# A fused attention and two feed-forward layers: block sums of the last weights made a stage earlier and kept in DRAM

### Which function is being tuned?

```python
x = np.ascontiguousarray(attn_out.transpose(0, 2, 1, 3)).reshape(B * S, H * D)   # 2304 x 512
h = x @ w1_in                      # 512 -> 2048
x = (h * (1.0 / (1.0 + np.exp(-h)))) @ w1_out      # 2048 -> 512
h = x @ w2_in                      # 512 -> 2048
r = np.maximum(h, 0.0)
return (s * (r * r) + b) @ w2_out  # 2048 -> 512
```

### What was edited?

- The four block sums of every pair of `w2_out` are made in the upward steps 6 to 16, in sixteen halves of 128 columns (`half_sum`): each half is loaded, summed by VectorE and stored to a DRAM tensor. In steps 10 to 14 there are two halves a step, otherwise one. Loading a pair later brings its sums from DRAM, so no sums of `w2_out` are left at the end.
- The sums of groups 1 and 2 of `g2` are made in steps 20 and 21, into places of their own; loads of groups 1 and 2 come in steps 18 and 19. Stores of the last two steps and the work on their results go behind the first groups.
- In the last downward tile, the last group (`i` = 6, 7) is run product by product, not row pair by row pair, and one product gets another PSUM bank. The products' order becomes 1, 2, 6, 7, 5, 3, 4.
- The adds of each output tile are put in another order; the last tile's output is stored in four quarters, not two halves.

```diff
-DORDER = [1, 2, 6, 5, 3, 7, 4]
+DORDER = [1, 2, 6, 7, 5, 3, 4]
...
-W_SUMS_AT.update({(i + 10, "c"): i for i in range(PAIRS, PAIRS + 5)})
 W_RAW_HIGH_AT = {(i - 3, "d"): i for i in range(3, PAIRS)}
-W_RAW_HIGH_AT.update({(i + 10, "c"): i for i in range(PAIRS, PAIRS + 5)})
-W_SUM_HIGH_AT = {(n, "d"): i for (n, _), i in W_SUMS_AT.items()}
-W_RAW_LOW_AT = {(n + 1, "b"): i for (n, _), i in W_SUMS_AT.items()}
-W_SUM_LOW_AT = {(n + 1, "c"): i for (n, _), i in W_SUMS_AT.items()}
+W_SUM_HIGH_AT = {(i - 3, "d"): i for i in range(3, PAIRS)}
+W_RAW_LOW_AT = {(i - 2, "b"): i for i in range(3, PAIRS)}
+W_SUM_LOW_AT = {(i - 2, "c"): i for i in range(3, PAIRS)}
+IN_STEPS = 5
+for _k in range(PAIRS, PAIRS + IN_STEPS):
+    W_RAW_HIGH_AT[_k + 10, "c"] = W_SUM_HIGH_AT[_k + 10, "d"] = _k
+    W_RAW_LOW_AT[_k + 10, "c"] = W_SUM_LOW_AT[_k + 11, "b"] = _k
+W_HALF_AT = [(n, "c") for n in range(6, 10)]
+W_HALF_AT += [(n, place) for n in range(10, 15) for place in "bc"] + [(15, "c"), (16, "c")]
+G_SUMS_AT = {(17, "c"): 0, (20, "c"): 1, (21, "c"): 2}
+G_HIGH_AT = {(17, "d"): 0, (23, "c"): 1}
+G_RAW_LOW_AT, G_SUM_LOW_AT = {(18, "b"): 0, (23, "c"): 1}, {(18, "c"): 0, (23, "c"): 1}
...
+        half_in = place("w2_half", REST - 1024, [P, 2, 2, P])
+        half_sums = place("w2_half_sums", REST + 1024, [P, 4, P])
+        early = {1: place("g2_early_1", REST - 1024, [P, 4, GROUP, P]),
+                 2: place("g2_early_2", REST + 36864, [P, 4, GROUP, P])}
...
+        def own_bank(m, k):
+            return m == ND - 1 and k == 5
         def acc(m, r):
             k = DORDER.index(r)
+            if own_bank(m, k):
+                return acc_banks[(m + 1) % 2][0][:, 0:DH]
             return acc_banks[m % 2][k // 2][:, k % 2 * DH:(k % 2 + 1) * DH]
...
+        def sums_of(g):
+            return early[g][:] if g in early else gs_f[g % GSLOTS][:, 3:SEVEN, 1]
+        def slot_free(eng, g):
+            if g == 1:
+                eng.wait_ge(p1_done, STEPS)
+            elif g == 2:
+                eng.wait_ge(p6_done, STEPS)
+            elif g == 3:
+                eng.wait_ge(p4_done, STEPS)
+            elif g:
+                eng.wait_ge(*groups_used(g - GSLOTS))
...
-                    if k >= 2:
+                    if k >= PAIRS:
+                        sp.wait_ge(half_stored, 16 * 2 * (i + 1))
+                    elif k >= 2:
...
+                        blocks = [block_of(0, 0), block_of(1, 0), block_of(1, 1),
+                                  w_sums_d[i].rearrange("p (m k) -> p m k", m=4)]
+                        targets = [wc_f[i][:, m, 1] for m in range(3)] + [wc_f[i][:, 3:SEVEN, 1]]
                     for target, block in zip(targets, blocks):
                         sp.dma_start(target, block).then_inc(loaded, 16)
+                def load_half(h):
+                    i, part = divmod(h, 2)
+                    if h == 0:
+                        sp.wait_ge(w2_summed, 4 * PAIRS)
+                    else:
+                        sp.wait_ge(half_summed, 4 * h)
+                    for n in range(2):
+                        sp.dma_start(half_in[:, n], w_out_v[1][2 * i + n].rearrange("p (d k) -> p d k", d=2)[
+                            :, :, part * P:(part + 1) * P]).then_inc(half_loaded, 16)
+                def store_half(h):
+                    i, part = divmod(h, 2)
+                    sp.wait_ge(half_summed, 4 * h + 4)
+                    sp.dma_start(w_sums_d[i].rearrange("p (m k) -> p m k", m=4)[:, :, part * P:(part + 1) * P],
+                                 half_sums[:]).then_inc(half_stored, 16)
...
+                def store_last(done, half, dh):
+                    m, columns = ND - 1, slice(dh * DH, (dh + 1) * DH)
+                    sp.wait_ge(y_step, Y_STEPS * m + done)
+                    sp.dma_start(out_v[2 * m + half][:, columns], o_sb[:, m % 2, half, columns]).then_inc(out_stored[half], 16)
...
+                def halves(n, place):
+                    for h, at in enumerate(W_HALF_AT):
+                        if at == (n, place):
+                            store_half(h)
+                            if h + 1 < len(W_HALF_AT):
+                                load_half(h + 1)
+                for k in range(PAIRS - 3):
                     load_factors(k)
                 store_x2(N1 - 1)
-                load_factors(PAIRS - 2)
                 for n in range(STEPS):
+                    if 1 <= n <= 3:
+                        load_factors(PAIRS - 4 + n)
                     if n == 1:
                         load_x2(1)
-                    if n == 2:
-                        load_factors(PAIRS - 1)
-                    if n in [t * PAIRS + 2 for t in range(1, NU - 1)]:
-                        load_x2(n // PAIRS + 1)
-                    if 0 <= n - 2:
+                    if n == PAIRS + 2:
+                        load_x2(2)
+                    if 2 <= n < STEPS:
                         store_odd(n - 2)
-                    if 0 <= n - 1:
+                    halves(n, "b")
+                    if n == 17:
+                        load_group(0)
+                    if n >= 1:
                         store_even(n - 1)
-                    if n == STEPS - PAIRS + 1:
-                        load_group(0)
+                    if n == 5:
+                        load_half(0)
+                    halves(n, "c")
+                    if n in (18, 19):
+                        load_group(n - 17)
                     if n > STEPS - PAIRS:
                         load_factors(n - 1 - STEPS + 2 * PAIRS)
-                    if n == STEPS - 2:
-                        load_group(1)
-                load_group(2)
+                load_group(3)
+                load_factors(2 * PAIRS - 1)
+                load_group(4)
+                load_group(5)
+                store_odd(STEPS - 2)
                 store_even(STEPS - 1)
-                store_odd(STEPS - 2)
-                load_group(3)
                 store_odd(STEPS - 1)
-                load_factors(2 * PAIRS - 1)
-                for g in range(4, GROUPS2):
+                for g in range(6, GROUPS2):
                     load_group(g)
                     if g % NG == 0 and g >= 2 * NG:
                         for half in range(2):
                             store_out(g // NG - 2, half)
-                for m in (ND - 2, ND - 1):
-                    for half in range(2):
-                        store_out(m, half)
                 for half in range(2):
-                    sp.wait_ge(out_stored[half], 16 * ND)
+                    store_out(ND - 2, half)
+                for done, half, dh in ((2, 0, 0), (5, 1, 1), (7, 0, 1), (8, 1, 0)):
+                    store_last(done, half, dh)
+                for half in range(2):
+                    sp.wait_ge(out_stored[half], 16 * (ND + 1))
...
+                    if i == 0 and own_bank(m, k):
+                        pe.wait_ge(y_step, Y_STEPS * (m - 1) + 2)
+                    first = 0 if k % 2 == 0 or own_bank(m, k) else 1
                     for q, (gp, wp) in enumerate(PASSES):
                         last = pe.matmul(acc(m, r), gs[g % GSLOTS][:, LEFT[r], gp, i % GROUP, :], wc[i][:, RIGHT[r], wp, :],
-                                         start=i + q + k % 2 == 0, stop=i == PAIRS - 1 and q == 2, skip_group_check=True)
+                                         start=i + q + first == 0, stop=i == PAIRS - 1 and q == 2, skip_group_check=True)
...
-                for m, j in DOWN:
+                for m, j in DOWN[:-1]:
                     for i in range(j * GROUP, (j + 1) * GROUP):
                         for r in DORDER if m + i else []:
                             down2(m, i, r)
+                for r in DORDER:
+                    for i in range(PAIRS - GROUP, PAIRS):
+                        down2(ND - 1, i, r)
...
+                g_raw_high(2)
+                g_sum_high(2)
+                w_raw_high(PAIRS + IN_STEPS)
+                w_sum_high(PAIRS + IN_STEPS)
+                relu_c22(STEPS - 1)
+                relu_c21(STEPS - 1)
+                square_odd(STEPS - 1)
+                for g in range(3, GROUPS2):
                     g_raw_high(g)
                     g_sum_high(g)
+                    if g == 3:
+                        for k in range(PAIRS + IN_STEPS + 1, 2 * PAIRS):
+                            w_raw_high(k)
+                            w_sum_high(k)
+                    if g == 4:
+                        scale_even(STEPS - 1)
...
+                def half_sum(h):
+                    ve.wait_ge(half_loaded, 32 * h + 32)
+                    if h:
+                        ve.wait_ge(half_stored, 16 * h)
+                    r0, r3, r1, r2 = (half_in[:, n, dh] for n in range(2) for dh in range(2))
+                    s1, s2, s3, s4 = (half_sums[:, m] for m in range(4))
+                    ve.tensor_tensor(s1, r3, r0, ALU.subtract).then_inc(half_summed, 1)
```

(174 more changed lines are left out.)

### Where does the old version spend its time?

One profiled execution on the slowest core, in us unless ns is written; L12 is line 12 of the kernel. 1 busy time (PEld: TensorE's weight loads), 2 busy tenths in 40 slices (PEclk: granted clock), 3 DMA queues, 4 the chain that ended last, 5 costly groups with the idle time before them and its releaser, 6 DMA issues.

```text
span 892.9 us, 17649 instructions
## 1 busy us (share of the span) xinstructions
PE 878.4 (98%) x6633; PEld 870.6 (98%) x6633; DVE 610.3 (68%) x1284; ACT 456.6 (51%) x1102; POOL 349.1 (39%) x348
## 2 busy tenths in 40 slices
PE   9999999999999999999999999999999979999998
PEld 8999999999999999999999999999999979999998
DVE  6677447657466376475565768755778899999883
ACT  6776444534535445445345557765878543444340
POOL 7888368778777597596651000000000000000000
PEclk9999999999999999999999999999999999999999
DMA  7765462442523422433004216242255634444431
GB/s 202 200 189 146 102 156 65 115 129 54 128 77 84 122 71 68 126 77 76 28 1 142 74 58 235 106 178 113 115 187 178 223 101 142 142 142 143 131 106 48
DMA packets 115124, 106.74 MB, mean 120 GB/s; under 512 B 40544, under 2 KB 97888, under 8 KB 115040
## 3 DMA queue, kind: packets, MB, share of 16 engines
q1 hardware_dynamic: 114880, 105.47, 39.8%
q10 hardware_dynamic: 160, 0.15, 0.1%
HBM read 71.63 MB, written 33.95 MB: 118 GB/s over the span
## 4 chain that ended last, share of the span: by engine, by line
PE 93%; DVE 2%; DMA 1%; ACT 1%; SPq 1%; issue 1%; POOL 0%; DVEq 0%; POOLq 0%; ACTq 0%
PE pY L1116 23%; PE pH L1111 21%; PE pY L1237 9%; PE pY L1211 8%; PE pH L1237 4%; PE pH L1211 4%; PE pS L926 4%; PE pO L1211 3%; PE pO L1237 3%; PE pS L1237 3%; PE pS L1211 3%; PE pS L929 2%; PE pO L996 1%; PE pH L1077 1%; PE pO L952 1%
## 5 line engine op out<-in xcount | busy, mean ns | idle before, releaser
L1116 PE MATMUL pY<-g_hl,w_hl 128*128 128x288 f32 x1536 | 234.9, 298 | 0.0
L1111 PE MATMUL pH<-x_hl,w_hl 128*128 128x288 f32 x1428 | 212.7, 296 | 0.0
L1116 PEld LDWEIGHTS pY<-g_hl,w_hl 128*128 128x128 f32 x1536 | 211.5, 189 | 0.9
L1111 PEld LDWEIGHTS pH<-x_hl,w_hl 128*128 128x128 f32 x1428 | 196.4, 189 | 0.2 <-DVE act L1715 0.2
L502 POOL TENSOR_TENSOR g_hl<-act,g_hl 128x288 fp32r<-128x288 f32 x112 | 90.4, 808 | 98.0 <-ACT g_hl L1272 98.0
L1715 DVE SCALAR_TENSOR_TENSOR act<-act,pH 128x288 f32<-128x288 f32 x128 | 57.3, 448 | 71.5 <-ACT act L1326 70.6
L1237 PE MATMUL pY<-w_hl,g_hl 128*128 128x256 f32 x720 | 98.0, 284 | 5.3 <-DVE w_hl L502 5.3
L1272 ACT ACTIVATE g_hl<-act 128x288 fp32r<-128x288 f32 x128 | 56.8, 445 | 87.7 <-DVE act L1715 87.6
L1326 ACT ACTIVATE act<-pH 128x288 f32<-128x288 f32 x128 | 52.8, 413 | 90.9 <-PE pH L1111 81.3
L1237 PEld LDWEIGHTS pY<-w_hl,g_hl 128*128 128x128 f32 x720 | 91.6, 192 | 5.7 <-issue 5.7
L2251 POOL TENSOR_TENSOR weighted<-p_rows,v_loc 128x896 f32<-128x896 f32 x54 | 91.2, 1691 | 4.4 <-issue 2.9
(11 more groups left out here) (226 smaller groups left out, 1520.9 us busy)
## 6 DMA issues: line engine op xcount, KB each, us to landing
g_loaded<-g_scratch SPq DMA_DIRECT2D x36, 512.0 KB, 3.5
vd_f<-vp SPq DMA_DIRECT2D x64, 144.0 KB
g_scratch<-g_even SPq DMA_DIRECT2D x24, 384.0 KB, 2.5
g_scratch<-g_odd SPq DMA_DIRECT2D x24, 384.0 KB, 2.5
qk_f<-qk SPq DMA_DIRECT2D x31, 292.0 KB, 3.4
v_loc<-vp SPq DMA_DIRECT2D x24, 240.0 KB, 4.9
score_bands<-act SPq DMA_DIRECT2D x42, 114.8 KB, 2.3
x_scratch<-y_sb SPq DMA_DIRECT2D x8, 576.0 KB, 3.7
```

What stands on the lines that cost most here:

```text
L1111: last = pe.matmul(pH[:, f % 2, 0:T1], w_in(wp, f)[:, c, :], x1[:, par, mp, c, :], start=c + n == 0, stop=c == C - 1 and n == 2)
L1116: last = pe.matmul(pY[:, c, 0:T1], w_out(wp, f)[:, c * P:(c + 1) * P], g_hl[:, f % RING, mp, 0:T1], start=f + n == 0, stop=f == NF - 1 and ...
```

### How long did it take before?

| | |
|---|---|
| time, median of 3 runs | 894.86 us (894.58 to 896.58) |
| the profiled execution: time, span | 894.65 us, 892.9 us |
| TensorE matmul busy | 878.4 us (98%) |
| VectorE busy | 610.3 us (68%) |
| ScalarE busy | 456.6 us (51%) |
| mean granted TensorE clock | 0.997 |
| chain that ended last | PE 93%, DVE 2%, DMA 1%, ACT 1%, SyncE queue 1% |

### What happened to the run time?

Run time went up by 1.0%.

The changed kernel takes 903.31 us (median of 6 runs, 902.94 to 910.71) against 894.79 us for the kernel before. Over all runs the ratio is 1.0105, with a 95% interval of 1.0081 to 1.0128 (the two medians alone give 1.0095): the change makes it slower by about 1%. The profiled execution took 903.11 us, its span is 901.3 us.

What follows compares the result with a forecast made beforehand. TensorE was taken to bound the stage, with time to win only where it idles or clocks lower. Terms: 894.9 - 6.8 (turn) - 1.0 (end) + 0.5 (new waits) = 887.6 us; predicted 887.4, range 884.8 to 891.2 us.

Steps and rivals of the forecast that it cites:

- the price of the new work: Steps 6 to 16, where PE is full: two half sums fill VectorE to 7.0 of 7.24 us; 0.5 us of new PE waits.
- The strongest way to a slower end: Upward steps with halves: VectorE waits for loads before adds PE needs, 1 us over eleven steps, 898 us; slower 0.08 overall.
- The gain at the turn: Upward to downward half: taking about 5 us of pair sums and two groups' sums off VectorE returns 6 to 7.5 us.
- a hole of 7.9 us: Turn to the downward half: PE idle 5.33 + 0.84 us, plus about 1.7 us lost to the slow clock.
- The end: After the last PE group: adds spread over that group and a quarter left to store save about 1 us.

### Why was the prediction wrong?

The forecast was 887.4 us (its own sum gives 887.6), in a range of 884.8 to 891.2 us; the kernel takes 903.31 us, against 894.79 us before.

**The main cause of the slowdown is a round trip through one buffer, twice a step.** Each of the sixteen half sums needs a load that is issued only after the sum before it has been made and its store issued; ten of them made VectorE wait, 25.2 us in all. One turn takes 5.1 us: sum 1.0, issue of the store 0.57, issue of the first of two loads 0.64, issue and landing of the second 2.7, with some hundredths between them. Five steps of the upward half have two turns, 10.2 us, where TensorE's 42 matmuls need 7.28 us. VectorE works in order, so the adds that TensorE needs stand behind the waiting sum. TensorE waited 10.6 us for them (2.0 us in the kernel before), and the upward half ended 13.8 us later. With as many sums and the same transfers but constant operands, and so no wait of VectorE for the load, the kernel took 888.20 us and the waits were gone; with true operands and a second buffer for four of the halves it took 889.05 us, and 1.7 us of these waits were left.

**The step that failed** is the price of the new work. The prediction said that each half waits for a load that starts only after the half before, and put down 0.5 us for all of it. It priced VectorE's busy time, an estimated 1.2 us a half (measured 1.0), found 7.0 us in a step of 7.24 us, and stopped there. The latency of the loop was not added up, though its largest part was at hand: a load of 128 KB of the same weights took a median of 2.1 us to land in the downward stage of the kernel before. With the sum (1.0 us) and two issues (0.57 and 0.64 us), as the trace after shows them, that is 4.3 us a half and 8.6 us in a step. In place of the 0.5 us the runs showed 13.8 us.

**The strongest way to a slower end, as the prediction put it, was the right mechanism:** VectorE waits for loads in front of adds that TensorE needs. It had 1 us a step over eleven steps, and 898 us. The loop is 2.9 us a step too long (10.2 - 7.28) in five steps with two halves, 14.5 us; where there was one half a step, TensorE stayed full up to 600 us. It was given too small a chance: all slower ends together had 0.08.

**The slow clock was left out of the price.** Waits are not the whole loss. In the upward half the granted clock fell to 0.50, the lower of TensorE's two levels, after the two longest waits (3.1 us up to 604.30 us, 2.65 us up to 630.73 us); what it lacked to 1.00 there adds up to 3.4 us. Of the 13.8 us, then, 8.6 are waits that the kernel before did not have and 3.4 are slower clock; the last 1.8 us no row assigns.

**The gain at the turn was there, but was cut by another order.** The prediction expected 6 to 7.5 us back of a hole of 7.9 us where the downward half begins. What follows the first downward matmul became 5.4 us shorter, of which 1.27 us are the end, so the turn gave 4.1 us. The old hole did go. But the load of the seventh group of `g2` (number 6) stood in SyncE's in-order queue behind the last three stores, which wait for work that had itself been put off; VectorE was idle for 3.15 us until it landed, by 739.20 us, and TensorE paid 2.5 us of waits at 743 and 750 us and more by a granted clock of 0.91 from 740 to 760 us. With that load issued ahead of the stores, the part after the first downward matmul shrank from 190.99 to 186.58 us. That is 9.8 us below the kernel before, more than the 7.8 us that the prediction had for the turn and the end together, and 8.5 us without the end: more than the whole hole was priced at. No run shows where the excess comes from.

**The end was right:** from the last matmul to the end of the span it is 1.27 us less, where the prediction said about 1 us.

With the second buffer and the load of group 6 ahead of the stores the kernel takes 886.04 us. By the spans that is 8.5 us at the turn and 1.3 us at the end, less 1.6 us by which the upward half still ends later: 8.2 us, where the prediction had 6.8 + 1.0 - 0.5 = 7.3 us. So that kernel lands inside the predicted range, but it is not the one that was predicted, and its terms are larger than forecast on both sides.

The Trainium skill, "DMA: Bandwidth & Descriptors", section "Rules for kernel authors", advises issuing a transfer early and waiting on its semaphore late, so that its fixed cost overlaps with compute. The trace agrees: with each load issued right behind the sum before it, landing in 2.7 us, TensorE had 10.6 us of waits, and 1.7 us when eight of the loads went out a sum earlier.

### What carries over to other kernels?

Work that is spread over the spare time of an in-order engine has two prices: its busy time, and the time of the loop in which it fetches its next operand. Add up sum, issue of the store, issue of the load and landing for one buffer, multiply by the turns in a step, and compare that with the step; a second buffer may cost little room, for instance a slot that rotates free. Spreading the turns out is not enough by itself: with about one half a step up to step 20 the kernel took 907.16 us, since the sums then met other loads in the same queue. When work is put off to the end of a list, look at what stands behind its stores in the same queue.

### What was not expected of the hardware?

A half's load took 2.7 us to land (median of the 32 loads), but 5.96 us when it was issued at 595.87 us, 3.6 us after a load of 1.5 MB (issued at 592.29 us, with 8.0 us to land). It gave the longest single wait of VectorE, 6.16 us, and TensorE's longest, 3.1 us. That it was this large load that slowed it was not tried by itself.

The granted clock fell to 0.50 after single waits of 3.1, 2.65 and 2.0 us of TensorE, and not after the five waits of 0.6 to 1.8 us between and behind the first two. But the length of the one wait does not settle it: with the load of group 6 ahead, the clock stayed at 1.00 after the same wait of 3.1 us, and with the second buffer after the same waits of 0.5 and 2.0 us behind the turn (clock: the third number from the end):

```profile
600.00:620.00 20.00, 13.09 (x71) 11.81 (x69) 8.94 (x25) 6.46 (x11) 0.00 (x0) 1.00 0.58 192
720.00:740.00 20.00, 17.47 (x144) 17.12 (x143) 15.60 (x33) 7.16 (x11) 0.00 (x0) 1.00 0.55 176
```

That last pair gives a price: from the first downward matmul to the end of the span it was 190.99 us in the changed kernel and 189.52 us with the second buffer (886.5 - 696.98), 1.5 us for one fall of the clock. What else decides whether it falls, no run here shows.
